# Attention and two gated feed-forward layers in 3-pass fp32r: the four linear layers in Strassen's seven block products instead of eight

## What was changed

Each layer's matrices are cut into 2 x 2 blocks, and the four output blocks are made from seven block products P1 to P7 (Winograd's form) instead of eight. Each product is still three matmuls per 128 x 128 tile. The sums of weight blocks are made on GpSimd and split on ScalarE and VectorE ("pieces", 16 for L1 in the prologue, 32 for the other layers, stored to HBM and loaded again as whole sets); the sums of token blocks are made on GpSimd (t1 to t4) and split into seven operands (high, low). Block sums of the outputs are made partly by accumulating onto a product in PSUM (P2 onto P1's bank, P3 onto P5's, P4 onto P7's), partly by VectorE additions from PSUM. The two token halves are 1,536 tokens apart, so a layer runs over all tokens before the next starts: attention, then L1 (3 groups of 8 pairs of output tiles), L2 (4 groups of 2), L3 (3 of 9), L4 (3 of 2). x, the hidden tensors and x2 go through HBM, four raw blocks per group. Attention's 24 steps run as two alternating chains of batches, with no layer matmuls between them. The output is written transposed. Operations that multiply:

| | matmuls before | matmuls after |
|---|---|---|
| fold | 192 of 512 columns | the same |
| L1 | 1,536 of 384 | 1,008 of 512 |
| L2 | 768 of 384 | 672 of 384 |
| L3 | 1,296 of 512 | 1,134 of 512 |
| L4 | 432 of 512 | 378 of 512 |

```diff
+P1, P6, P2, P5, P7, P3, P4 = range(7)
+WEIGHT_OF = (0, 4, 2, 3, 5, 6, 1)
...
+L1 = Layer(2, 512, 3, 8, 0, 0)
+L2 = Layer(4, 384, 4, 2, 3, 24)
+L3 = Layer(2, 512, 3, 9, 7, 32)
+L4 = Layer(3, 512, 3, 2, 10, 59)
...
+L2_PIECES = {3: (22, 23, 24), 4: (25, 26, 27), 5: (28, 29), 6: (30, 31)}
+LATE_ORDER = (P1, P2, P6, P5, P3, P7, P4)
...
+PRE = [("fold", 0), ("fold", 1), ("fold", 2), ("w12", 0), ("w12", 1), ("fold", 3), ("w12", 2),
+       ("w12", 3), ("w12", 4), ("fold", 4), ("w12", 5), ("w12", 6), ("w12", 7), ("fold", 5),
+       ("w12", 8), ("w12", 9), ("w12", 10), ("fold", 6), ("w12", 11), ("w12", 12), ("w12", 13),
+       ("fold", 7), ("w12", 14), ("w12", 15), ("table", 0), ("chunk", 0), ("chunk", 1),
+       ("chunk", 2), ("chunk", 3)]
...
+        def operand(group, o):
+            la = layer_of(group)
+            return (raw[la][:, 0], raw[la][:, 0], raw[la][:, 2], t_temp[la][:, :], raw[la][:, 1],
+                    raw[la][:, 3], raw[la][:, 0])[o]
+
...
         @block.sync
         def _(sp):
...
+            def load_raw(group):
+                la = layer_of(group)
+                if group:
+                    sp.wait_ge(t_lo, 7 * group)
+                for j in range(2):
+                    for half in range(2):
+                        sp.dma_start(raw[la][:, 2 * j + half].rearrange("p (k i) -> p k i", k=la.kh),
+                                     source[la][:, k_rows(la, j), tokens(la, group, half)])\
+                            .then_inc(raw_loaded, 16)
...
+            def load_piece(k):
+                kind, n, kk = PIECES[k]
+                rows = rows_l1 if k < L1_PIECES else rows_l2
+                if k:
+                    sp.wait_ge(piece_lo, k)
+                sp.dma_start(rows[:, 0:4], raw_dram[kind][n, kk]).then_inc(piece_loaded, 16)
+            def store_piece(k):
+                kind, n, kk = PIECES[k]
+                split = split_l1 if k < L1_PIECES else split_l2
+                sp.wait_ge(piece_lo, k + 1)
+                sp.dma_start(split_dram[kind][n, kk], split[:, :, :, :].rearrange("p a b c -> p (a b c)"))\
+                    .then_inc(piece_stored, 16)
...
+            for group in range(3, 7):
+                if group == 3:
+                    sp.wait_ge(product[P4], end_of(2))
+                for k in L2_PIECES[group]:
+                    load_piece(k)
+                    store_piece(k)
+                    if k == L2_PIECES[group][0]:
+                        if group < 6:
+                            h_stored((16, 24, 24)[group - 3])
+                        else:
+                            for p in range(2):
+                                sp.wait_ge(c_stored[p], 128)
+                        load_raw(group + 1)
+                        if group == 3:
+                            load_m(0)
+                if group == 6:
+                    sp.wait_ge(piece_stored, 16 * len(PIECES))
+                    load_m(1)
+                store_c(L2, group, x2_dram)
+
+            sp.wait_ge(product[P4], end_of(6))
+            for q in (2, 3, 4, 5, 7, 8):
...
         @block.gpsimd
         def _(pool):
+            def combine(rows, made, before):
+                nc.gpsimd.tensor_tensor(rows[:, 4], rows[:, 0], rows[:, 2], ALU.add).then_inc(made, 1)
+                nc.gpsimd.tensor_tensor(rows[:, 6], rows[:, 1], rows[:, 0], ALU.subtract).then_inc(made, 1)
+                pool.wait_ge(made, before + 1)
+                nc.gpsimd.tensor_tensor(rows[:, 5], rows[:, 4], rows[:, 1], ALU.subtract).then_inc(made, 1)
+                pool.wait_ge(made, before + 3)
+                nc.gpsimd.tensor_tensor(rows[:, 7], rows[:, 3], rows[:, 5], ALU.subtract).then_inc(made, 1)
...
+            def t2(group):
+                la = layer_of(group)
+                pool.wait_ge(t_lo, split_at(group, P1))
+                nc.gpsimd.tensor_tensor(raw[la][:, 0], raw[la][:, 3], t_temp[la][:, :], ALU.subtract)\
+                    .then_inc(t_made, 1)
...
+            for group in range(3, 7):
+                for k in L2_PIECES[group]:
+                    piece(k)
+                t1(group + 1)
+                t3(group + 1)
+                t2(group + 1)
+                t4(group + 1)
...
         @block.tensor
         def _(pe):
...
+            scores(0)
+            scores(1)
+            for i in range(STEPS):
+                attend(i)
+                if i + 2 < STEPS:
+                    scores(i + 2)
...
+            def multiply(group, p, o):
+                la, n = layer_of(group), pair_at(group, p)
+                if o == P1:
+                    weights_ready(group, p)
+                if p == 0:
+                    pe.wait_ge(t_lo, split_at(group, o))
+                if o == P1 and n >= 2:
+                    ready, count = x_read(n - 2)
+                    pe.wait_ge(ready, count)
+                if o == P6 and n >= 2:
+                    pe.wait_ge(v_done, n - 1)
+                if o == P2:
+                    pe.wait_ge(s1_done, n + 1)
+                if o == P5:
+                    if n >= 2:
+                        pe.wait_ge(c12_done, n - 1)
+                    else:
+                        pe.wait_ge(y_copied, STEPS - 1 + n)
+                if o == P7 and n >= 2:
+                    pe.wait_ge(c21_done, n - 1)
+                if o == P3:
+                    pe.wait_ge(v5_done, n + 1)
+                if o == P4:
+                    pe.wait_ge(c22_done, n + 1)
+                dst = bank[4 * (n % 2) + (0, 1, 0, 2, 3, 2, 3)[o]][:, 0:la.cols]
+                w, t, i = weights(group, p), t_slot[la][o], WEIGHT_OF[o]
+                for k in range(la.kh):
+                    cols = slice(k * la.cols, (k + 1) * la.cols)
+                    mm = three(dst, w[:, k, i, 0], w[:, k, i, 1], t[:, 0, cols], t[:, 1, cols],
+                               k == 0 and o in (P1, P6, P5, P7), k == la.kh - 1)
+                mm.then_inc(product[o], 1)
+
+            for group in range(N_GROUPS):
+                la = layer_of(group)
+                for p in range(la.pairs - 2):
+                    for o in range(7):
+                        multiply(group, p, o)
+                for o in range(7):
+                    multiply(group, la.pairs - 2, o)
+                    multiply(group, la.pairs - 1, o)
...
         @block.scalar
         def _(act):
...
+            def high(group, o):
+                free, count = (None, 0) if group == 0 else slot_free(group, o)
+                if free is not None:
+                    act.wait_ge(product[free], count)
+                if o in T_MADE:
+                    act.wait_ge(t_made, 4 * group + T_MADE[o])
+                else:
+                    act.wait_ge(raw_loaded, 64 * (group + 1))
+                copy(t_slot[layer_of(group)][o][:, 0], operand(group, o)).then_inc(t_hi, 1)
...
+            def snapshot(group, p):
+                la, n = layer_of(group), pair_at(group, p)
+                act.wait_ge(product[P1], n + 1)
+                if n >= 2:
+                    act.wait_ge(c22_done, n - 1)
+                if la is L3 and group == 7 and p < 2:
+                    act.wait_ge(c21_done, end_of(6))
+                copy(s1[la][:, n % 2], bank[4 * (n % 2)][:, 0:la.cols]).then_inc(s1_done, 1)
...
         @block.vector
         def _(dve):
...
+            def low(group, o):
+                dve.wait_ge(t_hi, split_at(group, o))
+                slot = t_slot[layer_of(group)][o]
+                minus(slot[:, 1], operand(group, o), slot[:, 0]).then_inc(t_lo, 1)
+
+            def v(group, p):
+                la, n = layer_of(group), pair_at(group, p)
+                dve.wait_ge(s1_done, n + 1)
+                if group == 7 and p == 1:
+                    for s in range(2):
+                        dve.wait_ge(c_stored[s], 256)
+                if la in (L2, L4):
+                    dve.wait_ge(c21_done, n - 1)
+                plus(n, v_sum[la][:, n % 2], s1[la][:, n % 2], P6).then_inc(v_done, 1)
+
+            def v5(group, p):
+                la, n = layer_of(group), pair_at(group, p)
+                dve.wait_ge(v_done, n + 1)
+                plus(n, s1[la][:, n % 2], v_sum[la][:, n % 2], P5).then_inc(v5_done, 1)
...
+            for group in range(3):
+                for p in range(6):
+                    v(group, p)
+                    v5(group, p)
+                    c22(group, p)
+                    if pair_at(group, p) < L1_PIECES:
+                        piece(pair_at(group, p))
+                    c12(group, p)
+                    c21(group, p)
+                    tail(group, p)
+                for p in (6, 7):
...
+            def lone_couple(group, follow):
+                if group == 3:
+                    low(3, P2)
+                    low(3, P5)
+                    v(3, 0)
+                    low(3, P7)
+                    v(3, 1)
+                    low(3, P3)
+                    low(3, P4)
+                else:
+                    v(group, 0)
```

(113 more changed lines are left out.)

1127 lines of the change are left out of this document (640 added, 487 removed).

## The computation

```python
state = gamma * state + outer(k_t, v_t); y_t = scale * q_t @ state   # batch 4, heads 8, seq 768, head_dim 64
x  = y as (3072 tokens, 512)
x2 = ((x @ w1) * (x @ w2)) @ w3 @ w_out       # w1, w2: 512 x 1024; w3: 1024 x 1024; w_out: 1024 x 512
h2 = max(max(x2 @ m1, x2 @ m2), x2 @ m3)      # m1, m2, m3: 512 x 768
out = h2 @ m_out                              # 768 x 512
```

## The kernel as it stood

| what | before |
|---|---|
| time, median of 3 runs | 950.25 us (949.54 to 950.6) |
| the profiled execution: time, span | 950.74 us, 948.9 us |
| PE busy | 934.7 us, 99% of the span |
| PEld, DVE, ACT, POOL busy | 835.9, 311.8, 186.8, 74.1 us |
| share of PE in the chain that ended last | 98% |
| granted TensorE clock | 9 tenths or more in all 40 slices, mean 1.00 |
| span 0 to 80 us: PE, DVE, ACT, POOL busy | 70.69, 38.20, 30.52, 33.23 us |
| chunk loads (24, of 1,024 KB each), issue to landing | median 4.8 us |
| x2 loads (6, of 1,024 KB each), issue to landing | median 5.6 us |
| moved by DMA | 62.29 MB |
| transfers of the main queue | 61.61 MB in 18.2% of the time of 16 DMA engines |

### One profiled run, no edit

One profiled execution on the slowest core, in us unless ns is written; L12 is line 12 of the kernel. 1 busy time (PEld: TensorE's weight loads), 2 busy tenths in 40 slices (PEclk: granted clock), 3 DMA queues, 4 the chain that ended last, 5 costly groups with the idle time before them and its releaser, 6 DMA issues.

```text
span 948.9 us, 12913 instructions
## 1 busy us (share of the span) xinstructions
PE 934.7 (99%) x5472; PEld 835.9 (88%) x5472; DVE 311.8 (33%) x542; ACT 186.8 (20%) x298; POOL 74.1 (8%) x52
## 2 busy tenths in 40 slices
PE   7989999999999999999999999999999999999998
PEld 6879999999999999999999988888888888888886
DVE  3365335244152341533513543023032031131120
ACT  3522112012021120211203422111121121121111
POOL 1731102011020110111100000000000000000000
PEclk9999999999999999999999999999999999999999
DMA  7742112122021220210014240100200200100001
GB/s 274 297 172 78 58 51 77 42 79 90 34 89 46 79 89 34 90 45 35 19 49 130 82 144 1 57 33 1 88 0 11 78 0 20 69 0 33 11 0 44
DMA packets 19533, 62.29 MB, mean 66 GB/s; under 512 B 1568, under 2 KB 5664, under 8 KB 16416
## 3 DMA queue, kind: packets, MB, share of 16 engines
q1 hardware_dynamic: 19488, 61.61, 18.2%
HBM read 49.03 MB, written 12.58 MB: 65 GB/s over the span
## 4 chain that ended last, share of the span: by engine, by line
PE 98%; DVE 1%; ACT 0%; DMA 0%; issue 0%; DVEq 0%
PE bank L329 31%; PE bank L331 30%; PE bank L330 30%; PE bank L365 3%; PE bank L385 3%; PE bank L378 2%; PE bank L397 1%; DMA fold_raw<-fold 0%; DVE x_lo L603 0%; ACT x_hi L504 0%; DVE state L657 0%; DVE state L659 0%; DVE wf_lo L603 0%; DVE x_out L683 0%; DVE fold_lo L603 0%
## 5 line engine op out<-in xcount | busy, mean ns | idle before, releaser
L329 PE MATMUL bank<-x_hi,w_hi 128*128 128x384 f32 x512 | 177.0, 346 | 2.7 <-DVE x_out L683 1.8
L330 PE MATMUL bank<-x_lo,w_hi 128*128 128x384 f32 x512 | 172.2, 336 | 0.0
L331 PE MATMUL bank<-x_hi,w_lo 128*128 128x384 f32 x512 | 172.1, 336 | 0.0
L504 ACT ACTIVATE h_hi<-h_sb 128x384 fp32r<-128x384 f32 (+1 forms) x100 | 56.4, 564 | 339.7 <-DVE h_sb L731 195.2
L329 PEld LDWEIGHTS bank<-x_hi,w_hi 128*128 128x128 f32 x512 | 96.0, 188 | 7.9 <-issue 3.1
L603 DVE TENSOR_TENSOR h_lo<-h_sb,h_hi 128x384 fp32r<-128x384 f32 (+1 forms) x100 | 80.3, 803 | 63.0 <-ACT h_hi L504 63.0
L330 PEld LDWEIGHTS bank<-x_lo,w_hi 128*128 128x128 f32 x512 | 96.1, 188 | 0.0
L331 PEld LDWEIGHTS bank<-x_hi,w_lo 128*128 128x128 f32 x512 | 96.1, 188 | 0.0
L330 PE MATMUL bank<-h_lo,wf_hi 128*128 128x384 f32 x256 | 85.9, 335 | 0.0
L329 PE MATMUL bank<-h_hi,wf_hi 128*128 128x384 f32 x256 | 85.8, 335 | 0.0
L331 PE MATMUL bank<-h_hi,wf_lo 128*128 128x384 f32 x256 | 85.8, 335 | 0.0
(11 more groups left out here) (58 smaller groups left out, 1158.2 us busy)
## 6 DMA issues: line engine op xcount, KB each, us to landing
chunk<-qkv SPq DMA_DIRECT2D x24, 1024.0 KB, 4.8
x_scratch<-x_out SPq DMA_DIRECT2D x8, 768.0 KB, 4.2
x_raw<-x_scratch SPq DMA_DIRECT2D x6, 1024.0 KB, 5.6
out<-o_sb SPq DMA_DIRECT2D x24, 256.0 KB, 2.0
fold_raw<-fold SPq DMA_DIRECT2D x7, 768.0 KB, 5.7
stage<-m2w SPq DMA_DIRECT2D x12, 384.0 KB, 3.4
w_raw<-w SPq DMA_DIRECT2D x8, 512.0 KB, 5.5
stage<-m2out SPq DMA_DIRECT2D x6, 256.0 KB, 4.5
```

The lines of the kernel that those rows point to most:

```text
L329: nc.tensor.matmul(dst, w_hi, v_hi, start=first, stop=False)
L330: nc.tensor.matmul(dst, w_hi, v_lo, start=False, stop=False)
L331: return nc.tensor.matmul(dst, w_lo, v_hi, start=False, stop=last)
L504: return nc.scalar.activation(dst, src, ACT.Copy)
```

## On the chip

Run time went up by 12.8%.

The change took 1,073.0 us (median, 1,069.8 to 1,076.2) against 950.4 us before: ratio 1.128, 95% interval 1.124 to 1.133. It is slower, and outside the predicted range.

The account below looks back on a forecast made before the run. The prediction took TensorE to bound the kernel before, busy for 99% of the span. Its terms summed as 950 - 99 + 10 + 20 + 45 + 20 = 946 us, taken as 944 because some waits may hide each other; range 908 to 978.

Parts of the forecast that it names:

- 99 us less for TensorE: In the four layers: fewer matmuls take TensorE 699 us instead of 798, with fold and attention work unchanged.
- attention by itself: In attention: standing alone, bound by TensorE or transfers, 24 steps take 103 us, 10 us more than its work.
- pieces in L2: In L2: P3 waits for v5 behind weight pieces, 20, 14, 7 and 4 us late in four groups, 45 us.
- at most 2.07 us for a split: In L4 and where groups meet in L1 and L3: seven splits, each up to 2.07 us, within a 20 us term.
- some 20 us: In L4 and where groups meet in L1 and L3: splits and GpSimd's token sums cost some 20 us.
- the prologue: Before and at the start of L1: sixteen weight pieces through two slots cost 20 us more than fold's matmuls.
- the clock: In L2: pieces stall 60 us or more and the clock drops after waits, about 970 us; slower overall had 0.41.

Follow-up runs that it names:

- the last complete kernel: Against the kernel before: the change with nothing left out, all queue-order cures, spread prologue pieces worked on one step later, token sums on VectorE; 946.6 us, ratio 0.996.

## Afterwards

### Why the prediction was wrong

The prediction was 944 us, range 908 to 978; the kernel took 1,073.0 us, ratio 1.128 (1.124 to 1.133).

**The main cause.** TensorE's work did shrink as forecast, but what feeds it got in its way, by three measured amounts. Making the 32 weight pieces (sums and splits of weight blocks) of L1 and L2 costs 97 us: without them the kernel took 976.2 us. The token sums cost 71 us more: without them as well it took 904.9 us. Of these 71, 41 come back when the same sums are made on VectorE instead of GpSimd (934.9 us): there they no longer shut VectorE's splits out of SBUF, and a sum is shorter too. The prologue's sixteen pieces cost 36 us: without 14 of them the change took 1,036.9 us. The three add up to 204 us. With all three gone and c22, an output sum, made ahead of the next group's first splits it took 859.6 us, 213 less than the change.

**Right: 99 us less for TensorE.** The four layers' matmuls were to take 699 us instead of 798. In the kernel of 859.6 us, where next to nothing holds them up, the layers took 704 us. That kernel is 91 us under the 950.7 of the kernel before, and attention by itself and a start-up are in it.

**Right: attention by itself.** Without layer matmuls between its steps it was forecast at 103 us and measured 100.

**Right in mechanism, wrong in size: pieces in L2.** The step was that v5, the sum that P3 accumulates onto, waits on VectorE behind two or three pieces, whose loads stand behind the raw blocks: 20, 14, 7 and 4 us in the four groups, 45 in all. The trace shows exactly that, but TensorE's waits were 26.8, 25.4, 17.9 and 12.5 us, 82.6 in all, and L2 was 94 us over its work, as the matmuls behind each wait ran at a lower clock. In every group VectorE stood idle for 14 to 21 us at the second piece; where there was a third, it was done 9 us after that. The forecast also took at most 2.07 us for a split, where one beside GpSimd's sums took 4.36 us in L2.

**Wrong: L1.** The step that failed most was to charge L1, L3 and L4 together with "some 20 us", for the splits and sums where groups meet, and L1 with no piece at all. L1 took 297 us against 233 of work; without its 22 pieces, 250. At one piece per pair of tiles the round trip (rows of one piece asked for about 10 us after those of the last) just filled a pair's 9.7 us of TensorE. But where a group ends two pieces stand in VectorE's queue ahead of v and v5, the output sums that TensorE needs next, and TensorE waited 10.2 us for v5. Over L1 it waited 23.6 us for v5 and 19.7 us for a pair's last product with P2 (h_left), which stands behind the pair's piece; without any piece these waits come to 3.4 and 4.7 us in the whole kernel. L1, L3 and L4 together were 91 us over their work instead of 20. That is 71 us missing from the sum, against 49 for L2 and 22 for the prologue.

**Wrong in size: the prologue.** Sixteen pieces between fold's blocks and the start of L1 were to cost 20 us; fold's end came 33 us over its matmuls and L1's start 8 us after attention, 42 in all. The DMA engines were busy for 39% of 40 to 60 us, while SyncE stood for 9.7 us at loads of piece rows with fold's next block behind them, so it was the waits in SyncE's queue and not bandwidth.

**Named and underpriced: the clock.** The forecast's way to the slower side was longer waits in L2 and a lower clock after them, 970 us, and the kernel came out 103 us above even that. The granted clock fell to 0.76 to 0.84 in windows of L2, and over the kernel the same matmuls were busy for 43 us more (864.9 against 822.3) than in the kernel where TensorE hardly waits. No term of the sum held that. These 43 us are no fourth loss: in the kernel of 859.6 us they are gone with the waits, so they are part of the three amounts above.

What stays open: how the 47 us between 904.9 us (no token sums) and 951.9 us (idle operations on GpSimd) divide between blocked splits and the raw buffer held longer; how the 41 us that VectorE's sums give back divide between the blocking and the shorter sums; and why ten runs of the last complete kernel spread over 942 to 951 us.

A complete kernel did get under the one before: with the next piece's load ahead of the last one's store, some of the pieces (those of the last two pairs of an L1 group, the third of an L2 group) behind output sums in the queues of VectorE and ScalarE, c22 ahead of the next group's first splits, nine of the prologue's sixteen pieces in attention's steps, and the token sums on VectorE, it took 946.6 us (ratio 0.996, 0.994 to 0.998). That is 126 us better than the change, and still 87 above what the products alone allow.

### What to carry to other kernels

When a change trades matmuls of a saturated TensorE for sums and splits on other engines, price it by stages: for each queue ask what stands in front of the operation that TensorE waits for, and how long its round trip is from load through every engine, rather than how busy an engine is on average. Side work with a long round trip belongs behind the sums that release TensorE, one piece at a time, with its load issued before the last piece's store and before bulk loads. Moved all at once, such work can make the next place wait: with the pieces moved behind L1's and L2's sums, TensorE's waits for v5 fell by 54 us and the kernel got no faster (1,044.0 us against 1,039.1). So compare every stage and not the one that was mended.

### What the hardware showed that was not expected

- GpSimd and VectorE took turns by whole operations when both read SBUF with two inputs: a split of 128 x 1,536 took 1.75 us alone and 4.1 to 5.0 us beside GpSimd's operations of the same size, which went from 3.5 us (alone) to 4.9 from start to start. Moving all token sums to VectorE (1.76 us for one of 1,536 columns) made the whole kernel 38 to 41 us faster, although VectorE then had more to do.
- A load of 256 KB took a median of 2.9 us when issued ahead of a store of 896 KB and 4.4 us behind it, and, in L2's second group, 10.2 us behind 3.1 MB of loads.
- The mean granted clock was 0.76 to 0.84 in stretches of L2 where TensorE was busy for 56 to 71% of the time, and 0.99 in L3 at 97%. Over the kernel TensorE was busy for 87 us at the lower of its two levels, of which about half, an estimate, is what the lower level cost.
